# The opening of a clustered attention kernel: first loads on two queues, first choice on VectorE alone, dummy matmuls, first score pass ahead of the clusters

## What was changed

The loads of the centroids and of the first k go from SyncE's DMA queue to ScalarE's, and two of head 0's six part copies too. ScalarE loads the table of the exponential early and does the second head's high part after the copy of the centroids. VectorE does every step of head 0's choice. TensorE runs matmuls of a tile of zeros (40, then 10, 10 and 8); the first matmul of each block of the score tiles 0 and 1 comes ahead of the turned clusters, and the second behind them. The second head's comparison and choice move behind the first two score tiles. The tile `nothing` (128 x 128, bf16) and the semaphore `nothing_set` are new.

```diff
 
         PART_DMAS, CLUSTER_DMAS = 16 * 6, 16 * 2
 
+        def high_parts(par):
+            hi = qk_hi[par]
+            return ((q_A[par][0:D, :], hi[0:D, :]), (q_B[par][0:D, :], hi[0:D, :]),
+                    (k_A[par][0:D, :], hi[D:P, :]), (k_A[par][D:P, :], hi[D:P, :]))
+
+        def low_rows(par):
+            lo = qk_lo[par]
+            return (q_A[par][D:P, :], lo[0:D, :]), (k_B[par][0:D, :], lo[D:P, :])
+
 
         SECTIONS, at = [], 0
         for mlp, tiles in ((1, FF1), (2, FF2)):
...
                 h = 2 * g + par
 
                 if first and par == 0:
+                    sp.wait_ge(qk_high, 1)
+                    for dst, src in high_parts(0):
+                        sp.dma_start(dst.bitcast(F32), src.bitcast(F32)).then_inc(parts_moved[0], 16)
                     sp.wait_ge(first_split_low, 1)
-                else:
-                    sp.wait_ge(qk_split, h)
+                    load_qk(2, 0)
+                    return
+                sp.wait_ge(qk_split, h)
                 sp.sem_inc(passed_sp, 1)
                 if not last:
                     load_qk(h + 2, par)
                 if not first:
                     sp.wait_ge(scores, NT * (h - 1))
-                hi, lo = qk_hi[par], qk_lo[par]
-                for dst, src in ((q_A[par][0:D, :], hi[0:D, :]), (q_A[par][D:P, :], lo[0:D, :]),
-                                 (q_B[par][0:D, :], hi[0:D, :]), (k_A[par][0:D, :], hi[D:P, :]),
-                                 (k_A[par][D:P, :], hi[D:P, :]), (k_B[par][0:D, :], lo[D:P, :])):
+                for dst, src in (*high_parts(par), *low_rows(par)):
                     sp.dma_start(dst.bitcast(F32), src.bitcast(F32)).then_inc(parts_moved[par], 16)
 
-                if not (first and par == 0):
-                    sp.wait_ge(clusters_out, h + 1)
-                    sp.dma_start(cluster_dram[par], cluster_T[:].bitcast(F32)).then_inc(clusters_stored, 16)
-                    sp.wait_ge(clusters_stored, 16 * h)
-                for i, dst in enumerate((q_B[par], k_B[par]) if not (first and par == 0) else ()):
+                sp.wait_ge(clusters_out, h + 1)
+                sp.dma_start(cluster_dram[par], cluster_T[:].bitcast(F32)).then_inc(clusters_stored, 16)
+                sp.wait_ge(clusters_stored, 16 * h)
+                for i, dst in enumerate((q_B[par], k_B[par])):
                     sp.dma_start(dst[D:D + C, :].bitcast(F32).rearrange("c (t n) -> c t n", t=NT),
                                  cluster_dram[par, :, i, :].rearrange("(t c) n -> c t n", c=C)
                                  ).then_inc(head_ready[par], 16)
...
                     sp.sem_inc(passed_sp, 1)
                     load_v(h + 2, par)
 
-            sp.dma_start(cent[:], centroids.rearrange("h c d -> (h c) d")).then_inc(cent_loaded, 16)
-            load_qk(0, 0)
+            sp.dma_start(qk_raw[0][0:D, :], q_heads[0]).then_inc(qk_loaded[0], 16)
             load_qk(1, 1)
             load_v(0, 0)
             load_v(1, 1)
...
                 pool.tensor_tensor(behind[:], rank_of[:], best_rank[:].unsqueeze(2).broadcast_to([P, QK, C]),
                                    ALU.subtract).then_inc(clusters, 1)
                 pool.wait_ge(clusters, 3 * h + 1)
-                if not (isinstance(h, int) and h == 0):
-                    pool.wait_ge(clusters_turned, h)
+                pool.wait_ge(clusters_turned, h)
                 pool.sem_inc(passed_pool, 1)
                 of = behind[:].rearrange("p (t a) c -> p a t c", a=2)
                 pool.tensor_scalar(cluster_rows[:, 0, :, :], of[:, 0, :, :], 0.0, -FAR, ALU.is_lt,
...
             pool.wait_ge(scale_set, 2)
             scale_qk(0, 1)
             low_qk(0, 1)
-            choose(0)
             choose(1)
             scale_qk(1, 0)
             low_qk(1, 0)
...
                 nc.scalar.copy(low_T[i % 2][:], psum[0:R3, at:at + P]).then_inc(low_taken, 1)
 
 
+            act.dma_start(cent[:], centroids.rearrange("h c d -> (h c) d")).then_inc(cent_loaded, 16)
+            act.dma_start(qk_raw[0][D:P, :], k_heads[0]).then_inc(qk_loaded[0], 16)
             act.wait_ge(const_mem, 3)
             nc.scalar.activation(cent_stat[:, 7:8], descending[:, 0:1], ACT.Sqrt)
             act.wait_ge(cent_sums, 1)
             nc.scalar.activation(cent_stat[:, 1:2], cent_stat[:, 0:1], ACT.Sqrt).then_inc(cent_root, 1)
+
+            nc.scalar.activation(neg_max[:, 3:4], descending[:, 0:1], ACT.Exp)
             act.wait_ge(scale_set, 2)
             high_qk(0, 0)
-            high_qk(0, 1)
             act.wait_ge(cent_turned, 1)
             act.wait_ge(cent_zeroed, 1)
             for i in range(2):
...
                 nc.scalar.copy(cent_blocks[rows, :, 2 * i * C:2 * (i + 1) * C].rearrange("p h (a c) -> p h a c", a=2),
                                bank(7, 2 * P)[rows].rearrange("p (a h c) -> p h a c", a=2, c=C)
                                ).then_inc(cent_ready, 1)
-            high_qk(1, 0)
+            act.wait_ge(first_split_low, 1)
+            for dst, src in low_rows(0):
+                act.dma_start(dst.bitcast(F32), src.bitcast(F32)).then_inc(parts_moved[0], 16)
+            high_qk(0, 1)
+            act.wait_ge(const_mem, 13)
+            nc.scalar.copy(U_turn[:, :, 0:P], identity[:].unsqueeze(1).broadcast_to([P, NT, P])).then_inc(U_laid, 1)
             act.wait_ge(clusters_turned, 1)
             nc.scalar.copy(q_B[0][D:D + C, :], first_rows(0)).then_inc(clusters_out, 1)
-            act.wait_ge(const_mem, 13)
-            nc.scalar.copy(U_turn[:, :, 0:P], identity[:].unsqueeze(1).broadcast_to([P, NT, P])).then_inc(U_laid, 1)
+            high_qk(1, 0)
             exp_tile(0, 0, 0)
-            take_clusters(0, 1)
             exp_tile(1, 1, 0)
             for n in range(3):
+                if n == 2:
+                    take_clusters(0, 1)
                 high_probs(n, n, n // 2)
                 exp_tile(n + 2, n + 2, 0)
             period(0, 0, True)
...
         @block.vector
         def _(dve):
 
+            nc.vector.memset(nothing[:], 0.0).then_inc(nothing_set, 1)
             nc.vector.memset(scale_rows[0:D, :], SCALE).then_inc(scale_set, 1)
             nc.vector.memset(scale_rows[D:P, :], 1.0).then_inc(scale_set, 1)
             st = cent_stat
...
             dve.wait_ge(scale_set, 2)
             nc.vector.scalar_tensor_tensor(qk_lo[0][:], qk_raw[0][:], scale_rows[:, 0:1], qk_hi[0][:].bitcast(F32),
                                            ALU.mult, ALU.subtract).then_inc(first_split_low, 1)
-            for h in range(2):
-                add_sims(h)
-                find_best(h)
-                mark_best(h)
-                choose_rank(h)
+            add_sims(0)
+            find_best(0)
+            mark_best(0)
+            dve.wait_ge(best_marked, 1)
+            nc.vector.tensor_tensor(rank_of[:], is_best[:],
+                                    descending[:].unsqueeze(1).broadcast_to([P, QK, C]), ALU.mult).then_inc(ranked, 1)
+            choose_rank(0)
+            dve.wait_ge(rank_chosen, 1)
+            nc.vector.tensor_tensor(behind[:], rank_of[:], best_rank[:].unsqueeze(2).broadcast_to([P, QK, C]),
+                                    ALU.subtract).then_inc(clusters, 1)
+            dve.wait_ge(clusters, 1)
+            of = behind[:].rearrange("p (t a) c -> p a t c", a=2)
+            nc.vector.tensor_scalar(cluster_rows[:, 0, :, :], of[:, 0, :, :], 0.0, -FAR, ALU.is_lt,
+                                    ALU.mult).then_inc(clusters, 1)
+            nc.vector.tensor_scalar(cluster_rows[:, 1, :, :], of[:, 1, :, :], 0.0, None,
+                                    ALU.is_equal).then_inc(clusters, 1)
             dve.wait_ge(clusters_turned, 1)
             nc.vector.tensor_copy(k_B[0][D:D + C, :], first_rows(1)).then_inc(first_k_rows, 1)
             max_tile(0, 0)
             max_tile(1, 1)
+            add_sims(1)
+            find_best(1)
+            mark_best(1)
             for n in range(3):
                 max_tile(n + 2, n + 2)
+                if n == 0:
+                    choose_rank(1)
                 low_probs(n, n, n // 2, 0)
                 low_probs(n, n, n // 2, 1)
             period(0, 0, True, 0)
...
 
         @block.tensor
         def _(pe):
+            def keep_warm(times):
+
+                for _ in range(times):
+                    nc.tensor.matmul(psum[:, 7 * BANK - P:7 * BANK], nothing[:], nothing[:], start=True, stop=True)
+
+            pe.wait_ge(nothing_set, 1)
+            keep_warm(40)
             pe.wait_ge(const_mem, 13)
 
             def compare(g, par, h8):
...
                                                identity_bf[:])
                 last.then_inc(clusters_turned, 1)
 
-            def score(n, i):
+            def score(n, i, parts=(0, 1)):
 
                 par, t = (i // NT) % 2, i % NT
                 if not (isinstance(n, int) and n < 2):
                     pe.wait_ge(exped, n - 1)
                 s = (i % 2) * 2 * BANK
```

(30 more changed lines are left out.)

## The program it belongs to

```python
# q, k, v: 2 x 8 x 768 x 64; centroids: 8 x 16 x 64
q_n, k_n, c_n = (a / (norm(a) + 1e-6) for a in (q, k, centroids))
q_assign = argmax(q_n @ c_n.T, axis=-1)
k_assign = argmax(k_n @ c_n.T, axis=-1)
scores = where(q_assign[..., :, None] == k_assign[..., None, :], q @ k.T / 8, -1e9)
attn = exp(scores - max(scores)); attn = attn / (sum(attn) + 1e-9)
x = concat_heads(attn @ v)                          # 2 x 768 x 512
u = x + (U, V low-rank mix of x along the sequence) # rank 32
x = u + relu(u @ w_ch1) @ w_ch2                     # 512 -> 2048 -> 512
h = relu(x @ w_in)                                  # 512 -> 1024
out = (h * sigmoid(conv3(h, conv_w))) @ w_out       # conv along the sequence
```

## The kernel as it stood

| | |
|---|---|
| time, median of 3 runs | 697.23 us (696.77 to 697.46) |
| the profiled execution: its time, its span | 696.93 us, 695.1 us |
| TensorE (PE) busy | 678.0 us, 98% of the span |
| weight loads (PEld), beside the matmuls | 630.6 us, 91% |
| VectorE (DVE) busy | 368.1 us, 53% |
| ScalarE (ACT) busy | 359.1 us, 52% |
| GpSimd (POOL) busy | 220.2 us, 32% |
| PE busy in the first of 40 slices of the span (17.4 us each) | 4 tenths |
| PE busy in the 39 others | 9 tenths or more, but 8 in the last |
| granted TensorE clock, all slices | 9 (90% or more) |

### Profiler output for the unedited kernel

How to read it: one execution, slowest core, us unless ns; L and a number is a source line. 1 busy time by engine, 2 the same in 40 slices (tenths; PEclk the granted TensorE clock), 3 DMA queues, 4 the chain that set the end, 5 groups by cost and what they waited for, 6 DMA issues and landing times. The chain is left out here.

```text
span 695.1 us, 13000 instructions
## 1 busy us (share of the span) xinstructions
PE 678.0 (98%) x4292; PEld 630.6 (91%) x4292; DVE 368.1 (53%) x729; ACT 359.1 (52%) x730; POOL 220.2 (32%) x232
## 2 busy tenths in 40 slices
PE   4999999999999999999999999999999999999998
PEld 3899999999999999999999999999999988999986
DVE  4688888888888886611111113111111178867565
ACT  3788787878788786422222222322222256656554
POOL 6544554554444301132222333772222200000000
PEclk9999999999999999999999999999999999999999
DMA  7654444445553320022121212212222203212422
GB/s 195 164 142 128 115 115 118 120 118 156 132 144 97 79 72 17 1 62 89 60 60 60 60 60 62 61 60 60 66 68 77 61 31 92 61 62 62 121 77 91
DMA packets 36545, 60.46 MB, mean 87 GB/s; under 512 B 8032, under 2 KB 14400, under 8 KB 36512
## 3 DMA queue, kind: packets, MB, share of 16 engines
q1 hardware_dynamic: 36512, 60.04, 31.2%
HBM read 36.53 MB, written 4.62 MB: 59 GB/s over the span
## 5 line engine op out<-in xcount | busy, mean ns | idle before, releaser
L978 DVE SCALAR_TENSOR_TENSOR k_A<-psum,q_A 128x768 fp32r<-128x768 f32 x31 | 29.7, 958 | 217.7 <-ACT q_A L688 217.7
L1196 PE MATMUL psum<-act_hi,wA_hi 128*128 128x384 f32 x384 | 128.6, 335 | 0.3 <-ACT h_pad L698 0.3
L1196 PE MATMUL psum<-act_hi,wA_lo 128*128 128x384 f32 x384 | 128.5, 335 | 0.0
L1196 PE MATMUL psum<-act_lo,wA_hi 128*128 128x384 f32 x384 | 128.4, 334 | 0.0
L688 ACT ACTIVATE q_A<-psum 128x768 fp32r<-128x768 f32 x31 | 25.2, 812 | 189.7 <-PE psum L1196 189.7
L850 DVE TENSOR_REDUCE neg_max<-psum 128x1 f32<-128x768 f32 x96 | 91.6, 955 | 35.1 <-PE psum L1134 34.2
L496 POOL TENSOR_TENSOR wA_lo<-rawA,wA_hi 128x512 fp32r<-128x512 f32 x34 | 44.4, 1307 | 206.6 <-ACT wA_hi L621 206.6
L861 DVE TENSOR_TENSOR probs_T_lo<-psum,probs_T_hi 128x384 fp32r<-128x384 f32 x192 | 101.3, 545 | 2.8 <-ACT probs_T_hi L582 2.8
L572 ACT ACTIVATE probs<-psum,neg_max 128x768 f32<-128x768 f32 x96 | 87.8, 914 | 1.0 <-DVE neg_max L850 0.8
L1235 PE MATMUL psum<-k_A,q_B 128*128 128x512 f32 (+1 forms) x256 | 86.8, 339 | 0.0
L1235 PE MATMUL psum<-q_A,q_B 128*128 128x512 f32 (+1 forms) x256 | 86.3, 337 | 0.0
(11 more groups left out here) (121 smaller groups left out, 1296.0 us busy)
## 6 DMA issues: line engine op xcount, KB each, us to landing
rawA<-in_moe_w_ch SPq DMA_DIRECT2D x32, 256.0 KB, 2.8
rawB<-in_moe_w_ch SPq DMA_DIRECT2D x32, 256.0 KB, 2.7
k_A<-qk_hi SPq DMA_DIRECT2D x32, 192.0 KB, 4.1
rawA<-in_moe_w_in SPq DMA_DIRECT2D x16, 256.0 KB, 2.9
rawB<-in_moe_w_out SPq DMA_DIRECT2D x16, 256.0 KB, 2.7
qk_raw<-in_q SPq DMA_DIRECT2D x16, 192.0 KB, 3.3
qk_raw<-in_k SPq DMA_DIRECT2D x16, 192.0 KB, 3.4
v_raw<-in_v SPq DMA_DIRECT2D x16, 192.0 KB, 2.4
```

The source lines that it names most:

```text
L978: nc.vector.scalar_tensor_tensor(halves(hid_lo[par][:]), hidden, 0.0, halves(hid_hi[par][:].bitcast(F32)), ALU.max, ALU.subtract).then_inc ...
L1196: last = nc.tensor.matmul(o, w[par][:, c, :], a[:, b, c, cols], start=(c == 0 and i == 0), stop=(c == KT - 1 and i == 2))
```

## Forecast, written ahead of the run

The prediction took TensorE, busy in 98% of the span, to bound the kernel. The third head's comparison starting 2.3 us sooner carries to the end: 697.2 less 2.3 is 694.9 us, range 693.3 to 697.0.

## Timing with the edit

New time over old: 1.0072, so slower.

The changed kernel takes 702.40 us (median of 4 runs, 700.62 to 703.35), the kernel before 697.28 us (696.77 to 697.46, 4 runs). The ratio is 1.0072, 95% interval 1.0050 to 1.0093: it is slower by 5.1 us. The profiled execution took 703.35 us, the longest of the four, with a span of 701.5 us.

A forecast was written before the change was run, and what follows sets the result against it.

The forecast's parts named there:

- TensorE bounds the kernel, so a shift of its opening reaches the end: Whole kernel: TensorE is busy in 98% of the span, so an earlier start of its unbroken work carries through.
- The comparison starts near 6.9 us and runs at the fast pace: Opening, first centroid comparison: starts near 6.9 us instead of 8.37, at 0.28 us a matmul instead of 0.42, halving its 2.8 us.
- the two terms named: Before the first comparison: centroid copy no longer behind the second head's split (0.94 us), first split some 0.4 us sooner.
- VectorE's own choice saves 1.1 us: Opening, choice of cluster, 11.18 to 15.45 us before: loses its hand-overs to GpSimd, about 1.1 us.
- The part copies are there near 11.7 us, and the completing score pass starts near 15 us: Opening, first scores: first pass waits for part copies until near 11.7 us; second pass near 15 us, 3 us sooner.
- The second head's rows end near 22 us and the third head's low part comes at 26.2 us: GpSimd chain: rows end near 22 us instead of 18.4; 2.21 and 1.81 us more with hand-overs; low part 26.2, was 22.5.
- The third head's comparison is wanted near 24 us: TensorE, after the opening: comparison wanted near 24 us, starts at 26.2 instead of 28.55, a gain of 2.3 us.
- The way to the slower side: Opening: waits between dummies bring the slow pace; GpSimd chain ends near 29.7 us, 1.1 us behind today's start; kernel 698.3 us.
- The chances: Whole kernel: faster by over 0.2% 0.70, within 0.2% 0.24, slower 0.06.

## Looking back

### Why the prediction was wrong

The prediction was 694.9 us, 2.3 us faster; measured were 702.40 us against 697.28, 5.1 us slower. The main cause is the place of the second head's comparison and choice, moved behind the first two score tiles. GpSimd makes the second head's cluster rows before it scales and lowers the third head, so the third head's low part came at 31.53 us instead of 22.49; TensorE idled 2.30 us for it, started the third head's comparison 3.04 us later, and then ran a stretch at half clock, which cost 1.59 us more. The move has a second price, on TensorE itself: the second head's comparison left a gap in which TensorE waits anyway and now takes 2.4 us, at half rate, behind the first scores. With this move alone put into the kernel before, it took 703.46 us against 696.56 (ratio 1.0103, interval 1.0086 to 1.0119). With GpSimd lowering the third head ahead of that choice, the changed kernel took 698.11 us (ratio 1.0027, interval 1.0006 to 1.0048). Without the dummy matmuls it took 699.28 us, and with the second head's comparison and choice back in their place as well, 695.48 us.

The step of the prediction that failed is the start of the third head's comparison. Its low part was put at 26.2 us and came at 31.53; TensorE was to want it near 24 us and wanted it at 29.29.

- **TensorE bounds the kernel, so a shift of its opening reaches the end.** Right. The first fold of weighted values started 4.63 us late, and the last copy of weighted values, 240 us on, was still 4.6 us late.
- **The comparison starts near 6.9 us and runs at the fast pace.** The pace was right (0.27 to 0.28 us a matmul instead of 0.40 to 0.42). The start was 7.59 us, and 7.03 in the traced run of the kernel with GpSimd's two steps exchanged; the two terms named, 0.94 and 0.4 us off 8.37, make 7.0 and not 6.9. VectorE read the sums at 9.13 us instead of 11.18.
- **VectorE's own choice saves 1.1 us.** It saved nothing here: 9.13 to 13.44 us, 4.3 us as before. One comparison of two tiles in SBUF took 1.80 us instead of 0.35, because it ran beside a GpSimd instruction of 1.80 us. Without the dummies the choice began 0.8 us later, missed that instruction and took 2.9 us (9.93 to 12.80), a little better than forecast: the dummies' faster comparison had brought the two together. The longer choice cost no time by itself, since TensorE then waited for the part copies until 13.59 us.
- **The part copies are there near 11.7 us, and the completing score pass starts near 15 us.** (The completing pass is the second matmul of each block of the first two score tiles.) This is the step that failed first, by 3.8 us. The copies came 1.9 us later than put, while the DMA engines were 96 to 99% busy from 10 to 20 us; that their load is the reason was not tested. Early in the 4.5 us of waiting the clock fell to half (it reads 0.94 from 5 to 10 us and 0.50 from 10 to 25 us), and the score blocks, ten dummies (1.2 us), the transposes, eight more dummies and the second head's comparison (2.4 us) ran at half rate. The first fifty dummies lie ahead of this wait and the other eighteen behind it, so none of them filled it. Without them the completing pass started at 17.13 us instead of 18.84.
- **The second head's rows end near 22 us and the third head's low part comes at 26.2 us.** The chain was the right one, and GpSimd's two durations held (2.21 and 1.80 us). It was mis-sized ahead of them: the rows ended at 27.46 us, the low part came at 31.53. Of these 5.3 us 3.8 are the late score pass. From that pass to the low part the forecast left 11.2 us; it took 12.7 us with the comparison at half rate, and 11.5 us without dummies, with the comparison at full rate.
- **The third head's comparison is wanted near 24 us.** It was wanted at 29.29 us. With GpSimd's two steps exchanged it waited for nothing and still started at 28.57 us, where it had started at 28.55 before the change. So the changed opening had no 2.3 us to give, even without the wait for GpSimd.
- **The way to the slower side.** It was named, with 698.3 us: the clock falls in the waits and the GpSimd chain ends near 29.7 us. That was the true course, with a chain 1.8 us longer still. One term was missing in it: the half rate that follows TensorE's wait for GpSimd, 1.59 us in the changed kernel, 3.15 us in the one without dummies, 3.20 us with the move alone. 698.3 with 1.8 and 1.6 us added is 701.7 us. A wait in the last block, 3.3 us against 1.7, differs between kernels that do the same there (0.6 to 3.3 us), so I do not put it down to the change.
- **The chances.** 0.70 for faster rested on a slack of 2.3 us in a chain through four engines, each of whose steps I had taken at its best. 0.06 for slower was too little for a course that was already worked out.

What stays open: with GpSimd's order exchanged, the first fold starts at 34.13 us as before, yet the median is 1.6 us longer, and its six runs spread over 4.2 us (696.12 to 700.34), where those of the kernel before spread over 1.7 us. The one traced took 697.50 us; its last copy of weighted values is at 273.5 us, as before (273.6), and its wait in the last block is 2.4 us against 1.7. What lengthens the others is not known. How much of the 2.4 us that the comparison takes behind the scores reaches the end in the changed kernel was not separated from the wait for GpSimd. What dummies alone would do to the kernel before was not tried.

### What to carry to other kernels

When work of one unit is moved later on the critical engine, look at what stands behind it in the order of every other engine: here GpSimd had 4 us of the third head's preparation queued behind the second head's choice, and that became the new end. Before a helper queue's order is kept, ask which entry is wanted first; to exchange two entries took the loss from 5.1 to 1.6 us. Ask too whether the moved work leaves a gap in which the engine waits anyway: the second head's comparison had stood in such a gap, and behind the scores it took 2.4 us of TensorE's own time. And count a wait of TensorE of some 2 us as more than its length, since the clock may fall behind it.

### What the hardware showed that I had not expected

- **A wait costs again after it is over.** In the changed kernel without its dummy matmuls TensorE waited 2.51 us, resumed at 28.73 us with matmuls of 0.28 us, and 0.9 us later they took 0.37 to 0.40 us; the granted clock read 0.71 and then 0.50 (1.2 GHz) in the windows from 28 and from 32 us. The first fold of a pair of tiles came 8.73 us behind the start of the comparison, against 5.58 us in the kernel before. The Trainium skill, page "TensorE: Matmul & The Clock Gate", section "HAM oscillation — how this bites in real kernels", tells of the same thing, waits between bursts after which the next burst starts at half rate; here the traces agree, save that without dummies, and in the changed kernel (a wait of 2.30 us), the rate fell only after the burst had begun; with the second head's move alone (a wait of 1.73 us) the burst began at half rate, with 0.42 us for its first matmul.
- **More work at the start did not mean a higher clock.** In the changed kernel TensorE was busy for 4.84 us of the window from 15 to 20 us and all through the next, and the clock read 0.50 in both. Without the dummies it was busy for only 3.40 us from 15 to 20 us, and the four matmuls of the completing score pass took 0.94 us there instead of 1.62, at full rate. Why is open.
- **VectorE stood still beside GpSimd.** In the changed kernel the comparison with the best similarity, two inputs in SBUF, took 1.80 us from 10.11 us on, and the GpSimd instruction beside it ran from 9.90 to 11.70 us; with GpSimd's two later steps exchanged the same pair met again (1.82 us from 9.54 us on, beside 9.35 to 11.15 us); the median of all sixteen of its kind is 0.35 us. Where it started at 10.91 us, close to the end of GpSimd's (without dummies), it took 0.36 us. The Trainium skill, page "GPSIMD Engine Reference", section "1. Specifications", says that GpSimd shares its SBUF interfaces with VectorE, with contention for VectorE instructions with two SBUF inputs; the traces agree.
- **The granted clock of a profile can be silent at the start.** In the kernel before it reads 1.00 over the first 25 us, but neighbouring 64-column matmuls start 0.21 us apart there and 0.11 us apart from 28.55 us on. The pace of the matmuls is what tells the level.
